# Seven products in place of eight in the last layer of a channel MLP

**Profiler page.** One profiled execution on the slowest core, in us unless ns is written; L12 is line 12 of the kernel. 1 busy time (PEld: TensorE's weight loads), 2 busy tenths in 40 slices (PEclk: granted clock), 3 DMA queues, 4 the chain that ended last, 5 costly groups with the idle time before them and its releaser, 6 DMA issues.

```text
span 991.4 us, 14950 instructions
## 1 busy us (share of the span) xinstructions
PE 919.2 (93%) x5808; PEld 826.2 (83%) x5808; DVE 364.7 (37%) x626; ACT 224.8 (23%) x407; POOL 196.7 (20%) x204
## 2 busy tenths in 40 slices
PE   5777666789999999999999999999999999999997
PEld 4666566689999899999999998888999989999996
DVE  5898877862222222222222222452221212121211
ACT  4777722221111111111111111321111111111110
POOL 0964126789400000000000089000000000000000
PEclk8999977799999999999999999999999999999999
DMA  9999324361110010010100333673010101010000
GB/s 235 242 233 217 119 64 127 113 224 59 46 64 1 1 63 0 27 36 0 64 1 1 129 120 145 213 255 116 1 64 1 64 0 63 0 44 20 32 1 32
DMA packets 90434, 80.23 MB, mean 81 GB/s; under 512 B 59212, under 2 KB 62092, under 8 KB 90392
## 3 DMA queue, kind: packets, MB, share of 16 engines
q1 hardware_dynamic: 88856, 74.93, 25.9%
q0 software_dynamic: 1536, 4.72, 1.4%
HBM read 56.02 MB, written 23.61 MB: 80 GB/s over the span
## 4 chain that ended last, share of the span: by engine, by line
PE 78%; issue 5%; ACT 5%; DVE 4%; DMA 4%; POOL 2%; SPq 1%; DVEq 0%; ACTq 0%; POOLq 0%
PE ps L623 25%; PE ps L622 25%; PE ps L621 24%; DMA xB<-x_mid,mirror 2%; ACT sc L881 2%; PE ps L660 2%; PE ps L742 1%; PE ps L636 1%; ACT vo L871 1%; DVE eo L1025 1%; ACT vo L868 1%; DMA ubE<-u_out 1%; ACT kT L860 1%; ACT qT L860 1%; PE ps L672 0%
## 5 line engine op out<-in xcount | busy, mean ns | idle before, releaser
L1196 DVE SCALAR_TENSOR_TENSOR hl<-ps,hh 128x384 fp32r<-128x384 f32 x168 | 93.7, 558 | 453.7 <-ACT hh L948 453.7
L621 PE MATMUL ps<-unh,w1h 128*128 128x384 f32 x672 | 228.7, 340 | 0.8 <-DVE unl L1172 0.7
L623 PE MATMUL ps<-unh,w1l 128*128 128x384 f32 x672 | 226.2, 337 | 0.0
L622 PE MATMUL ps<-unl,w1h 128*128 128x384 f32 x672 | 225.5, 336 | 0.0
L948 ACT ACTIVATE hh<-ps 128x384 fp32r<-128x384 f32 x168 | 82.7, 492 | 539.7 <-PE ps L623 539.7
L623 PE MATMUL ps<-w2h,hl 128*128 128x512 f32 x504 | 199.2, 395 | 0.0
L622 PE MATMUL ps<-w2l,hh 128*128 128x512 f32 x504 | 198.9, 395 | 0.0
L621 PE MATMUL ps<-w2h,hh 128*128 128x512 f32 x504 | 195.9, 389 | 0.0
L621 PEld LDWEIGHTS ps<-unh,w1h 128*128 128x128 f32 x672 | 126.3, 188 | 7.0 <-DVE unl L1172 1.5
L622 PEld LDWEIGHTS ps<-unl,w1h 128*128 128x128 f32 x672 | 126.3, 188 | 5.4
L623 PEld LDWEIGHTS ps<-unh,w1l 128*128 128x128 f32 x672 | 126.1, 188 | 0.0
(11 more groups left out here) (115 smaller groups left out, 1009.2 us busy)
## 6 DMA issues: line engine op xcount, KB each, us to landing
w_raw<-in_moe_w_ch SPq DMA_DIRECT2D x8, 1024.0 KB, 6.6
w_raw<-in_moe_w_ch SPq DMA_DIRECT2D x8, 768.0 KB, 4.6
xt<-x_out SPq DMA_DIRECT2D x20, 256.0 KB, 3.6
ub<-u_mid SPq DMA_DIRECT2D x6, 768.0 KB, 4.5
x_out<-ub SPq DMA_DIRECT2D x6, 768.0 KB, 3.6
q_in<-in_q SPq DMA_DIRECT2D x16, 256.0 KB, 5.7
k_in<-in_k SPq DMA_DIRECT2D x16, 256.0 KB, 4.7
v_in<-in_v SPq DMA_DIRECT2D x16, 256.0 KB, 3.8
```

Of the source, the lines that this page charges most:

```text
L621: mm(out_, lhs[0], rhs[0], start=first, stop=False)
L622: mm(out_, lhs[0], rhs[1], start=False, stop=False)
L623: return mm(out_, lhs[1], rhs[0], start=False, stop=last)
L1196: nc.vector.scalar_tensor_tensor(hl_[:, j % 2, :], ps[:, j % 4, 0:BLK], 0.0, hh_[:, j % 2, :].bitcast(F32), ALU.max, ALU.subtract)\
```

**Old kernel.**

| what | value |
|---|---|
| three timed runs | 990.77, 992.93, 993.9 us; median 992.93 us |
| span of the profiled execution (its own time is not recorded apart from it) | 991.4 us |
| TensorE busy | 919.2 us, 93% of the span |
| GpSimd busy | 196.7 us, 20% |
| granted TensorE clock, mean of the span | 0.978 |
| matmuls of MLP E, first and last start | 677.8 and 985.2 us |

**Task.**

```python
def _moe2_ref(x, w_tok1, w_tok2, w_ch1, w_ch2):      # x: 4 x 576 x 512
   xt = x.transpose(0, 2, 1)
   h = np.maximum(xt @ w_tok1, 0.0) @ w_tok2          # token mix, 576 -> 256 -> 576
   u = x + h.transpose(0, 2, 1)
   h2 = np.maximum(u @ w_ch1, 0.0) @ w_ch2            # channel MLP, 512 -> 1536 -> 512
   return u + h2

def reference(q, k, v, ...):
   x = windowed attention(q, k, v)                    # 8 heads, window 64
   x = _moe_ref(x, w_ch1, w_ch2)                      # 2-D Fourier mix, layer norm, MLP 512 -> 2048 -> 512
   return _moe2_ref(x, w_tok1, w_tok2, moe2_w_ch1, moe2_w_ch2)
```

**Patch.** E's output layer goes to blocks of 256 tokens. The 256 tokens, the hidden width (slices `q` and `q + 6`) and the 512 output columns are each halved, and the eight products of quadrants become Strassen's seven products of sums and differences of quadrants, accumulated in seven half banks of PSUM over six steps `q`. The weight's combinations are made and split by GpSimd (`combine`), those of the hidden layer by VectorE and ScalarE in each step, and VectorE adds the seven results into the residual (`collect`). The raw second weight goes to SBUF that MLP C uses until its end; before, it was loaded while C's last block ran.

```diff
+EB = 2 * P
+NEB = B * S // EB
+EQ = F2 // P // 2
+NM = 7
+LAG = 2
...
# SyncE
             for n in range(4):
                 sp.wait_ge(mC["h_ready"], n0 + (n + 1) * group)
                 load_w1(sp, w1b, group, n)
-                sp.wait_ge(mC["h_used"], n0 + (n + 1) * group + 2)
-                load_w2(sp, w2b, group, n)
+            sp.wait_ge(mC["h_used"], NBLK * NF1 + 2)
+            for n, (at, size) in enumerate(((0, 4), (4, 2))):
+                for m_, kh, chalf in QUADRANTS:
+                    src = w2b.rearrange("(k q p) (c n) -> k c p q n", k=2, p=P, c=2)[kh, chalf, :, at:at + size, :]
+                    sp.dma_start(wc_raw(at, size)[:, :, m_, :], src).then_inc(wc_in[n], 16)
             for t in range(NT):
                 load_part(1, t, True)
             store_block(mC, x_out, NBLK - 1, PAIRS - 1, 1)
             sp.wait_ge(mC["y_out"][1], 16 * PAIRS)
             for t in range(NT):
                 load_rest(0, t)
...
# GpSimd
-            for j in range(NF2):
-                split_w1(j, NF2 // 4, 2)
-                split_w2(j, NF2 // 4, 2)
+            def combine(q):
+                pool.wait_ge(wc_in[0 if q < 4 else 1], 16 * len(QUADRANTS))
+                raw, lo, hi = wc_raw(q, 1)[:, 0, :, :], wc_lo(q), wch[:, q, :, :]
+                tt = pool.tensor_tensor
+                tt(raw[:, 1:3, :], raw[:, 0:4:3, :], raw[:, 4:6, :], ALU.add)
+                pool_done(tt(raw[:, 6, :], raw[:, 0, :], raw[:, 5, :], ALU.add))
+                pool_done(tt(raw[:, 3:5, :], raw[:, 3:5, :], raw[:, 0:6:5, :], ALU.subtract))
+                pool_done(pool.tensor_copy(hi, raw))
+                tt(lo, raw, hi.bitcast(F32), ALU.subtract).then_inc(wc_ready, 1)
+            for q in range(EQ):
+                split_w1(q, NF2 // 4, 2)
+                split_w1(q + EQ, NF2 // 4, 2)
+            for q in range(EQ):
+                combine(q)
...
# TensorE
+            def pair_hidden(i, b, q):
+                slot, g = b % 2, b * EQ + q
+                pe.wait_ge(pair_relu, i * 2 * EQ + g + 1)
+                pe.wait_ge(w1_ready, NF1 + 2 * (q + 1))
+                if q == 0:
+                    pe.wait_ge(uET_lo, i * 4 + b * 2 + 2)
+                for half in range(2):
+                    j = q + EQ * half
+                    for ct in range(CT):
+                        last = product(ps[:, g % 3, EB * half:EB * half + EB],
+                                       (w1h[:, ct, P * j:P * j + P], w1l[:, ct, P * j:P * j + P]),
+                                       (uEh[slot][:, ct, :], uEl[slot][:, ct, :]), ct == 0, ct == CT - 1)
+                last.then_inc(pair_ready, 1)
+            def pair_output(i, b, q):
+                g = b * EQ + q
+                pe.wait_ge(pair_lo, i * 2 * EQ + g + 1 + LAG)
+                pe.wait_ge(wc_ready, q + 1)
+                for m_ in range(NM):
+                    if q == 0 and m_ % 2 == 0:
+                        pe.wait_ge(acc_done, (i * 2 + b) * ACC_STEPS + ACC_FREE[m_ // 2])
+                    acc = ps[:, 4 + m_ // 2, EB * (m_ % 2):EB * (m_ % 2) + EB]
+                    l_, r_ = (oph[q % 2][:, m_, :], opl[q % 2][:, m_, :]), (wch[:, q, m_, :], wc_lo(q)[:, m_, :])
+                    mm(acc, l_[0], r_[0], start=q == 0 and m_ % 2 == 0, stop=False, skip_group_check=True)
+                    mm(acc, l_[0], r_[1], start=False, stop=False, skip_group_check=True)
+                    last = mm(acc, l_[1], r_[0], start=False, stop=q == EQ - 1, skip_group_check=True)
+                    ...
+                last.then_inc(pair_used, 1)
+            def mlp_block(i, b, more):
+                for q in range(EQ):
+                    if q + LAG < EQ or more:
+                        pair_hidden(*ahead(i, b, q))
+                    if more and q in FLIP_E:
+                        flipE(*next_block(i, b), FLIP_E.index(q), 3)
+                    pair_output(i, b, q)
...
# ScalarE: relu, then the high part of the seven operands
+                act.activation(hr[q % 2][:, :, 0::4, :], ps[:, q % 3, :].rearrange("p (j t c) -> p t j c", j=2, t=2), ACT.Relu)
+                act.copy(oph[q % 2][:, :, :], operands(q)).then_inc(pair_hi, 1)
...
# VectorE: sums of quadrants, then the low part
+                tt(hr[q % 2][:, :, 1, :], hr[q % 2][:, :, 0, :], hr[q % 2][:, :, 4, :], ALU.add)
+                tt(flat[:, 2:4, :], flat[:, 0::9, :], flat[:, 5:3:-1, :], ALU.subtract)
+                tt(flat[:, 7, :], flat[:, 5, :], flat[:, 4, :], ALU.add).then_inc(pair_sums, 1)
+                tt(opl[q % 2][:, :, :], operands(q), oph[q % 2][:, :, :].bitcast(F32), ALU.subtract).then_inc(pair_lo, 1)
...
# VectorE, once a block: nine adds of the seven results into the residual
+            def collect(i, b):
+                ...
```

More of the change, by code:

```diff
@@ L45 @@
 NBLK = B * S // BLK
+EB = 2 * P
[3 more added lines that the diff above has]
+LAG = 2
+ACC_STEPS = 9
+ACC_FREE = (3, 5, 8, 9)
+FLIP_E = (2, 3)
 MASKED = -8.0e9
@@ L147, in build @@
         ub = [sb("ub0", [P, SUB, C], F32, 146.5), sb("ub1", [P, SUB, C], F32, 170.75)]
-        ubE = [sb("ubE0", [P, SUB, C], F32, 176.75), ub[1]]
+        ubE = [sb("ubE0", [P, 4, EB], F32, 176.75), sb("ubE1", [P, 4, EB], F32, 170.75)]
+        uEh = [sb("uEh0", [P, CT, EB], F32R, 134.5), sb("uEh1", [P, CT, EB], F32R, 142.5)]
+        uEl = [sb("uEl0", [P, CT, EB], F32R, 138.5), sb("uEl1", [P, CT, EB], F32R, 146.5)]
+        hr = [sb("hr0", [P, 2, 5, P], F32, 150.5), sb("hr1", [P, 2, 5, P], F32, 155.5)]
+        oph = [sb("oph0", [P, NM, P], F32R, 182.75), sb("oph1", [P, NM, P], F32R, 186.25)]
+        opl = [sb("opl0", [P, NM, P], F32R, 189.75), sb("opl1", [P, NM, P], F32R, 193.25)]
+        wch = sb("wch", [P, EQ, NM, EB], F32R, 64)
+        wcl4 = sb("wcl4", [P, 4, NM, EB], F32R, 106)
+        wcl4_raw = sb("wcl4_raw", [P, 4, NM, EB], F32, 106)
+        wcl2 = sb("wcl2", [P, 2 * CT, F1], F32R, 0)
+        wcl2_raw = sb("wcl2_raw", [P, 2 * CT, F1], F32, 0)
         un = sb("un", [P, 2, C], F32, 154.5)
@@ L179, in build @@
         tok_in = sem("tok_in")
+        wc_in = [sem(f"wc_in{n}") for n in range(2)]
+        wc_ready = sem("wc_ready")
         pool_step = sem("pool_step")
@@ L233, in build @@
         mlp = {}
-        for name in "CE":
+        for name in "C":
             mlp[name] = dict(
-                ub=ub if name == "C" else ubE,
+                ub=ub,
                 u_in=[sem(f"u_in{name}{n}") for n in range(2)],
@@ L244, in build @@
             )
-        mC, mE = mlp["C"], mlp["E"]
+        mC = mlp["C"]
         NF1, NF2 = F1 // P, F2 // P
+        uE_in = [sem(f"uE_in{n}") for n in range(2)]
+        uET_ready = sem("uET_ready")
+        uET_hi = sem("uET_hi")
+        uET_lo = sem("uET_lo")
+        pair_ready = sem("pair_ready")
+        pair_relu = sem("pair_relu")
+        pair_sums = sem("pair_sums")
+        pair_hi = sem("pair_hi")
+        pair_lo = sem("pair_lo")
+        pair_used = sem("pair_used")
+        acc_ready = sem("acc_ready")
+        acc_done = sem("acc_done")
+        outE = [sem(f"outE{n}") for n in range(2)]
         PAIRS = NBLK // 2
@@ L268, in tile, with wc_raw, operands, wc_lo @@
             return (i, t) if t < NT else (i + 1, t - NT)
+        QUADRANTS = ((0, 0, 0), (5, 1, 1), (3, 1, 0), (4, 0, 1))
+        def wc_raw(q, n):
+            return wcl4_raw[:, q:q + n, :, :] if q < 4 else \
+                wcl2_raw[:, 0:NM, F2 + EB * (q - 4):F2 + EB * (q - 4 + n)].rearrange("p m (q n) -> p q m n", n=EB)
+        def operands(q):
+            return hr[q % 2][:, :, :, :].rearrange("p a b c -> p (a b) c")[:, 1:1 + NM, :]
+        def wc_lo(q):
+            return wcl4[:, q, :, :] if q < 4 else wcl2[:, 0:NM, F2 + EB * (q - 4):F2 + EB * (q - 3)]
+        def next_block(i, b):
+            return (i, 1) if b == 0 else (i + 1, 0)
+        def ahead(i, b, q):
+            return (i, b, q + LAG) if q + LAG < EQ else (*next_block(i, b), q + LAG - EQ)
         def stand_alone(eng):
@@ L471, in _, with rows_of, load_uE @@
             sp.wait_ge(xd_lo, after(LAST, NT, NT - 1))
-            load_block(sp, mE, u_out_d, 0, 0)
+            def rows_of(t_):
+                return t_.rearrange("b s c -> (b s) c").rearrange("(n j p) c -> n p j c", p=P, j=2)
+            def load_uE(b):
+                sp.dma_start(ubE[b % 2][:, :, :].rearrange("p (j a) n -> p j (a n)", j=2), rows_of(u_out_d)[b])\
+                  .then_inc(uE_in[b % 2], 16)
+            load_uE(0)
             for t in range(NT):
@@ L476, in _ @@
                 sp.wait_ge(yd_out[t], 16 * B)
[L477 to L482, removed]
+            load_uE(1)
+            for b in range(NEB):
+                sp.wait_ge(acc_done, ACC_STEPS * (b + 2))
+                sp.dma_start(rows_of(out)[b], ubE[b % 2][:, :, :].rearrange("p (j a) n -> p j (a n)", j=2))\
+                  .then_inc(outE[b % 2], 16)
+                if b + 2 < NEB:
+                    sp.wait_ge(outE[b % 2], 16 * (b // 2 + 1))
+                    load_uE(b + 2)
```

(146 more changed lines are left out.)

**Predicted.** The prediction took MLP E as bound by TensorE, with mix and DMA both near their limits after the change. Sum: 992.9 - 12 - 1 + 14 + 1 + 1 = 996 us, range 985 to 1006.

**Effect.** The edit cost 1.6% of the run time.

The changed kernel takes 1008.86 us (median of four runs, 1005.63 to 1010.69), the kernel before, run beside it, 993.41 us. The ratio is 1.0161, with a 95% interval of 1.0136 to 1.0187: slower by 15 to 16 us, and above the range that was forecast. The profiled execution took 1010.69 us, its span 1008.9 us against 991.4.

A forecast was written before the change was run, and what follows sets the result against it.

The forecast's parts named there:

- MLP E by seven products, one flip less: MLP E: seven products save about 12 us of TensorE time, one flip less at its start about 1 us.
- weight load ahead of the mix's loads, with its clock loss: Token mix: 3.1 MB of second weight queued first delay it 14 us; TensorE's pause may cost 1 us of clock.
- GpSimd's arithmetic during the mix: Token mix: GpSimd's combinations of the second weight were given no cost, as they should end before they are needed.
- longer collection at the end: End of the kernel: a longer last collection adds 1 us.
- MLP E's gain: MLP E: matmuls go from 301 us to 2430 of 256 columns at 0.119 us, 289 us; about 12 us saved.
- the lag of two steps: MLP E: vector engines' new work, some 2 to 3 us of each 5.4 us step, should hide behind this lag.

**Why the prediction was wrong, and on the right side only by luck.**

The forecast was 996 us, 3 us slower than before; 1008.9 us were measured, 15 to 16 us slower. The main cause of the measured loss is GpSimd's arithmetic on the second weight (its sums, copies and subtractions) during the token mix: while a GpSimd instruction ran, it stopped VectorE's subtractions that read two SBUF tiles. Those are `xdl`, which make the low part of the mix's input, and TensorE waits for them. Without that arithmetic the changed kernel took 990.7 us, 18 us less. With the copies and subtractions cut into pieces of 256 columns, it took 992.8 us. The unchanged kernel with about 50 us of such GpSimd work beside its mix took 1008.7 us.

| term | forecast | measured | from |
|---|---|---|---|
| MLP E by seven products, one flip less | -13 | -9.8 | the change with weight load and arithmetic both left out: 982.8 against 992.6 us before |
| weight load ahead of the mix's loads, with its clock loss | +15 | +7.9 | the load added to that: 990.7 against 982.8 us |
| GpSimd's arithmetic during the mix | 0 | +18 | with it 1008.9, without 990.7 us (the kernel before beside them: 993.4 and 992.6) |
| longer collection at the end | +1 | -0.6 | last matmul to the end, 6.4 us before, 5.8 after |

The last row is read from the traces and lies inside the first term, since every run with the new E has it. With both left out, the mix's loads still wait for C's end, which by that trace costs about 1 us; so, as an estimate, the first term is nearer to -10.8 and the second to +8.9.

That the kernel got slower, as forecast, is luck. The terms that the forecast did price come, as measured, to 990.7 us, 1.9 us faster than the kernel before. Only the term that it put at nothing made the change a loss.

- **The step that failed** was "GpSimd's combinations should end before they are needed", which put that arithmetic at no cost. The combinations did end in time, at 690.1 us, 23 us before E's output layer began at 713.41. But being in time was the wrong question. While it runs, GpSimd shares something with VectorE: an `xdl` of 0.68 us grew to as much as 3.9 us, and one that began beside a GpSimd instruction ended about 0.55 us after that instruction. The Trainium skill, page "SBUF — State Buffer", section "Who interferes with whom", states the rule: VectorE's second SBUF input comes through a port shared with GpSimd, and the one that comes second waits for the whole instruction of the other. The trace agrees, down to `yd`, the residual addition, which has one input in PSUM and stayed at 0.68 us.
- **Why a few microseconds on VectorE cost 18.** In the mix each batch's `xdl` releases TensorE's next matmuls and there was hardly any slack: TensorE was busy in all but 1.8 us of the mix before. The last residual addition of batches 0, 1 and 2 came 14.6, 21.3 and 27.5 us later than before (C's later end taken off); with the arithmetic left out and the load kept, 8.7, 9.6 and 9.6 us later. The last difference, 17.9 us, is the 18 us of the table. Batches 1 and 2 lost 6.7 and 6.2 us each. About half of that is waiting for `xdl` (3.3 and 3.2 us of idle TensorE); behind the pauses the granted clock was 0.50 for a while, so the matmuls there ran at half speed.
- **The weight load was the right mechanism with too large a size.** The forecast held that the queue stalls for 14 us, worked out with 301 GB/s, that all of this reaches TensorE, and that its clock costs 1 us more. With the load kept and the arithmetic left out, the first residual loads went out 11.4 us later than before (C's end taken off), and the DMA engines moved 332 to 361 GB/s between 620 and 635 us. TensorE idled for 6.2 us. The clock cost more than forecast: behind the pause it was 0.50, and 13 matmuls fit into 5 us where 24 did, which is about 2.3 us. Part of the delay fell into slack, since the first residual addition before had waited for TensorE and not for its load. The loss is not won back later, as forecast: it is 8.7 us in batch 0 and 9.6 us in batch 2.
- **MLP E's gain was right in kind, about 3 us too large.** From E's first matmul to its last, 8.9 us were saved where 12 were forecast. The narrow matmuls took 0.120 us (8.63 us for 72) instead of the 0.119 (1.78 us for 15) read from another stage, which over 2430 of them makes about 2.9 us. TensorE's trace shows no wait in E, so the lag of two steps, by which the hidden layer runs ahead of the output layer, hid the vector work.

**What to carry to other kernels.**

Work moved to an idle engine is not free because it ends in time: look at what the engines beside it do meanwhile, and at which of them holds the critical chain. Where GpSimd must work beside VectorE operations that read two SBUF tiles, keep its instructions short: cutting 1792 columns into pieces of 256 bought back 16 of 18 us here without removing any work, which made the changed kernel level with the kernel before (992.8 against 992.6 us) and no faster. When a change gains some 10 us in a stage of 307, first price what its preparation does to the stages that it is hidden under.

**What the hardware showed unexpectedly.**

- The blocking follows the operands: among VectorE operations of the same 128x512 size, only the subtraction with two SBUF inputs was slowed (from 0.68 to as much as 3.9 us); those that read one input from PSUM stayed at 0.68 to 0.69 us beside the same GpSimd instructions.
- It goes both ways: GpSimd's 256-column sum took 0.72 to 0.74 us when undisturbed and 1.17 to 1.19 us when such a VectorE subtraction was running.
- A pause of TensorE cost more than its own length: it was busy at full clock, paused for 3.3 us, and behind the pause the granted clock was 0.50 (1.2 instead of 2.4 GHz), and the window from 670 to 675 us held 10 matmuls where a full one holds 24.
